# Attention, gated MLP and eight experts on one core: filler matmuls in the first batch's attention, low halves moved from GpSimd to VectorE, and the experts' seven products in another order

### What is the reference?

```python
# attention: q, k, v are [2, 8, 576, 64]
q_d, k_d, v_d = means over groups of 4 positions (144 positions)
out_up    = repeat(softmax(q_d k_d^T / 8) v_d, 4)
out_local = softmax(where(|i - j| < 4, q k^T / 8, -1e9)) v
x = (out_up + out_local) as [1152, 512]
# gated MLP: w_gate, w_val [512, 1536], w_out [1536, 512]
x = (silu(x @ w_gate) * (x @ w_val)) @ w_out
# experts: w_gate [512, 8], w1 [8, 512, 1024], w2 [8, 1024, 512]
P = exp(x @ w_gate - max)
8 times: P /= P.sum(1); P /= P.sum(0); P *= N / E
out = sum_e P[:, e:e+1] * (relu(x @ w1[e]) @ w2[e])
```

### Which lines change?

It has four parts. (1) `KEEP = 2`: for the units 2 to 13 of the first batch (12 units) `unit_transpose` runs two matmuls of the bf16 identity by itself, 512 columns wide, into the bank that the transposes are about to write, and waits for `e_ready` only behind them. (2) The four low halves that POOL made are made by DVE, one at the end of each of the steps 8 to 11. (3) In the experts, the order is P1, P2, P6, P5, P7, P3, P4; B11 and B21 lie together (`SB1`, two parts), B22 alone; the banks of A and C change places from group to group (`a_bank`); a third gathered copy, `p5`, is made by ACT, and ACT itself writes the block C21, so that DVE adds three times per group, not five. (4) The routing's steps are placed anew.

```diff
-SUMS_UP, SUMS_SEEN = (12, 16, 20, 24), (13, 17, 20, 25)
+SUMS_UP, SUMS_SEEN = (15, 17, 20, 22), (16, 19, 20, 23)
+def a_bank(g):
+    return 2 * (g % 2)
...
 # POOL
-for n in range(SLOTS):
-    pool.wait_ge(w_hi, n + 1)
-    nc.gpsimd.tensor_tensor(ring_lo[:, n, :], raw[:, n, :], ring_hi[:, n, :].bitcast(F32),
-                            ALU.subtract).then_inc(w_ready, 1)
...
 # DVE, first batch, end of step s
+if W_STEP < s <= W_STEP + SLOTS:
+    chunk(s - W_STEP - 1, CH)
...
 # PE, unit_transpose(u)
-pe.wait_ge(e_ready, u + 1)
 pe.wait_ge(setup, len(OFFSETS) + 3)
 if before(u) is not None:
     pe.wait_ge(pt_ready, before(u) + 1)
+if b == 0 and u >= 2:
+    for _ in range(KEEP):
+        nc.tensor.matmul(ps[:, bank(u) + T_BANK, :], ident_b[:],
+                         ident_b[:].unsqueeze(1).to_broadcast([P, 4, P]), start=True, stop=True)
+pe.wait_ge(e_ready, u + 1)
...
 # PE, expert, group g, as it now stands (routing's calls left out)
+a, b = a_bank(g), 2 - a_bank(g)
+multiply(a, w1_part(SB1, P), x_quarter(0, 0), True)            # waits w1_ready 1, c11_done
+multiply(b, w1_part(SB1 + W2X, P), x_quarter(1, 0), True)      # c21_done; expert 0: y_out
+multiply(a, w1_part(ST2, P), s_quarter(0), False)              # w1_ready 2, p1_copied
+multiply(D_BANK, w1_part(ST1, P), x_quarter(0, 1), True)       # c12_done, w1_ready 3; expert 0: s_ready 8
+multiply(a, w1_part(ST3, P), s_quarter(1), False)              # u2_copied
+multiply(D_BANK, w1_part(SB22, P), s_quarter(2), False)        # w1_ready 4, p5_copied
+multiply(a, w1_part(ST4, P), x_quarter(1, 1), False)           # w_ready, c22_done
...
 # ACT, group g, as it now stands
+p1 <- banks a             # product 1 done
+w2_hi, w1_b1              # w1_b1: product 2 done
+u2 <- banks a             # product 3 done
+w1_t2
+p5 <- bank D              # product 4 done
+w1_t13, w1_b22            # products 5 and 6 done
+h2 (C21) <- banks a       # product 7 done
+w1_t4
...
 # DVE, route_step: largest_logit 4 -> 5, top_logit 6 -> 9, shift_logits 9 -> 12, first rows 11 -> 13
 # PE, route_step: top_logits_row 5 -> 6, spread_top 7 -> 9
```

More of the change, by code:

```diff
@@ L146, in build @@
         u2 = put("u2", [P, 2, MC])
+        p5 = put("p5", [P, 2, MC])
         later = at[0]
@@ L292, in build @@
         WARM_FIRST, WARM = 3, (2, 2)
+        KEEP = 2
         START, PERIOD = 4, 5
@@ L603, in w1_raw, with w1_b1 @@
                 return raw[:, slot, :].rearrange("p (k h m) -> p k h m", k=KD, h=2)
-            def w1_b11(c, slot, product):
-                w1_hi_part(c, 0, 0, w1_slot(SB11), w1_raw(slot)[:, 0:2, 0, :], product)
+            def w1_b1(c, slot, product):
+                w1_hi_part(c, 0, 0, w1_slot(SB1, 2), w1_raw(slot)[:, :, 0, :], product)
             def w1_t2(c, product):
@@ L651, in expert @@
                         act.wait_ge(c11_done, e * G + g)
[L652 to L656, removed]
+                    nc.scalar.copy(p1[:], banks(a_bank(g))).then_inc(p1_copied, 1)
                     act.wait_ge(w_load[(2 * g + 1) % SLOTS], e * 32 + 16 * ((FIRST_E + 2 * g + 1) // SLOTS + 1))
                     nc.scalar.copy(w2_hi[:, g, :], raw[:, (2 * g + 1) % SLOTS, :]).then_inc(w2_hi_ready, 1)
+                    if g < G - 1:
+                        act.wait_ge(w_load[slot], e * 32 + 16 * ((FIRST_E + 2 * (g + 1)) // SLOTS + 1))
+                        w1_b1(c, slot, base + 2)
                     if routing and g == 0:
@@ L666, in expert @@
                     if g or not routing:
[L667 to L671, removed]
+                        act.wait_ge(c12_done, e * G + g)
+                    nc.scalar.copy(u2[:], banks(a_bank(g))).then_inc(u2_copied, 1)
                     if g < G - 1:
                         w1_t2(c, None)
-                        w1_t13(c, base + 4)
-                        w1_b2(c, slot, base + 6)
-                        w1_t4(c, base + 7)
+                    act.wait_ge(product_done, base + 4)
+                    if g or not routing:
+                        act.wait_ge(c22_done, e * G + g)
+                    nc.scalar.copy(p5[:], banks(D_BANK)).then_inc(p5_copied, 1)
+                    if g < G - 1:
+                        w1_t13(c, base + 5)
+                        w1_b22(c, slot, base + 6)
+                        if routing and g == 1:
+                            act.wait_ge(logits_shifted, 1)
+                            nc.scalar.activation(probs[:], probs[:], ACT.Exp).then_inc(probs_exp, 1)
                     else:
@@ L682, in expert @@
                         tile_hi(e, 1, 0, NF2)
+                    act.wait_ge(product_done, base + 7)
+                    nc.scalar.copy(tokens(h2[:, 2 * g, :], 1), banks(a_bank(g))).then_inc(c21_done, 1)
+                    if g < G - 1:
+                        w1_t4(c, None)
                 for idx in range(2, NTT):
@@ L1448, in expert @@
                         pe.wait_ge(s_ready, 6)
+                    pe.wait_ge(w1_ready, now * 4 + 2)
                     pe.wait_ge(p1_copied, now + 1)
-                    multiply(A_BANK, w1_part(ST2, P), s_quarter(0), False)
+                    multiply(a, w1_part(ST2, P), s_quarter(0), False)
                     if routing:
@@ L1456, in expert @@
                         pe.wait_ge(s_ready, 8)
+                    pe.wait_ge(w1_ready, now * 4 + 3)
                     multiply(D_BANK, w1_part(ST1, P), x_quarter(0, 1), True)
@@ L1469, in expert @@
                     pe.wait_ge(w_ready, e * CH_E + (FIRST_E + 2 * g + 1))
-                    pe.wait_ge(c22_begun, now + 1)
-                    multiply(C_BANK, w1_part(ST4, P), x_quarter(1, 1), False)
+                    pe.wait_ge(c22_done, now + 1)
+                    multiply(a, w1_part(ST4, P), x_quarter(1, 1), False)
                     if routing:
```

102 lines of the change are left out of this document (45 added, 57 removed).

### What did one profiled run look like?

The page is one execution under the profiler, slowest core; times in us unless marked ns, Lnnn a source line. Parts: engine busy times, 40 slices in busy tenths (PEclk is TensorE's granted clock), DMA queues, the critical chain, the costliest instruction groups (busy, mean ns, idle before and its releaser), DMA issues.

```text
span 1103.1 us, 17767 instructions
## 1 busy us (share of the span) xinstructions
PE 1088.6 (99%) x6970; PEld 999.8 (91%) x6970; DVE 644.3 (58%) x1112; ACT 375.8 (34%) x607; POOL 34.4 (3%) x36
## 2 busy tenths in 40 slices
PE   8989999999999999999999999999999999999998
PEld 5879999999998988998998899899889889989987
DVE  5676665556558875664475375557437636644742
ACT  2336664344324431332242142223223313322321
POOL 3440000000000000000000000000000000000000
PEclk7569999999999999999999999999999999999999
DMA  7353112222230210120030021012002101200111
GB/s 185 111 181 87 64 43 68 77 77 67 72 109 21 77 39 20 58 77 20 19 106 27 0 85 48 19 53 80 19 19 76 39 18 57 76 19 19 38 38 48
DMA packets 30225, 64.98 MB, mean 59 GB/s; under 512 B 12396, under 2 KB 14700, under 8 KB 30188
## 3 DMA queue, kind: packets, MB, share of 16 engines
q1 hardware_dynamic: 30188, 64.47, 18.8%
HBM read 62.10 MB, written 2.36 MB: 58 GB/s over the span
## 4 chain that ended last, share of the span: by engine, by line
PE 95%; DVE 3%; DMA 1%; issue 1%; ACT 1%; SPq 0%; DVEq 0%
PE ps L1140 56%; PE ps L1420 31%; PE ps L1212 2%; PE ps L1167 2%; PE ps L1181 1%; PE ps L1217 1%; DMA kt<-kT 1%; PE ps L1229 1%; PE ps L1161 1%; PE ps L1192 0%; DVE w_lo L707 0%; DVE x_lo L707 0%; DVE xf L904 0%; SPq L343 0%; DVE h L1074 0%
## 5 line engine op out<-in xcount | busy, mean ns | idle before, releaser
L1140 PE MATMUL ps<-w_hi,h_hi 128*128 128x512 f32 x576 | 224.4, 390 | 0.0
L1140 PE MATMUL ps<-w_lo,h_hi 128*128 128x512 f32 x576 | 224.2, 389 | 0.0
L1140 PE MATMUL ps<-w_hi,h_lo 128*128 128x512 f32 x576 | 224.2, 389 | 0.0
L642 ACT ACTIVATE h_hi<-h 128x1024 fp32r<-128x1024 f32 (+1 forms) x80 | 77.2, 975 | 253.7 <-PE ps L1140 218.2
L1020 DVE SCALAR_TENSOR_TENSOR acc<-ps,prob_e,acc 128x512 f32<-128x512 f32 x63 | 47.3, 750 | 190.6 <-PE ps L1140 190.6
L1420 PE MATMUL ps<-x_hi,w_hi 128*128 128x288 f32 x512 | 151.2, 295 | 1.0 <-DVE x_lo L707 1.0
L1420 PE MATMUL ps<-x_hi,w_lo 128*128 128x288 f32 x512 | 150.8, 294 | 0.0
L1420 PE MATMUL ps<-x_lo,w_hi 128*128 128x288 f32 x512 | 150.6, 294 | 0.0
L1140 PEld LDWEIGHTS ps<-w_hi,h_lo 128*128 128x128 f32 x576 | 108.1, 188 | 22.4
L1140 PEld LDWEIGHTS ps<-w_lo,h_hi 128*128 128x128 f32 x576 | 108.1, 188 | 22.2
L1140 PEld LDWEIGHTS ps<-w_hi,h_hi 128*128 128x128 f32 x576 | 108.1, 188 | 22.0
(11 more groups left out here) (133 smaller groups left out, 1757.7 us busy)
## 6 DMA issues: line engine op xcount, KB each, us to landing
raw<-w SPq DMA_DIRECT2D x64, 512.0 KB, 3.5
raw<-w_up SPq DMA_DIRECT2D x24, 512.0 KB, 3.6
raw<-w_out SPq DMA_DIRECT2D x16, 384.0 KB, 2.9
vw<-v SPq DMA_DIRECT2D x10, 252.0 KB
qt<-qT SPq DMA_DIRECT2D x4, 576.0 KB, 5.3
kt<-kT SPq DMA_DIRECT2D x4, 576.0 KB, 6.4
v<-v SPq DMA_DIRECT2D x8, 288.0 KB
out<-acc SPq DMA_DIRECT2D x9, 256.0 KB, 2.0
```

What stands on the lines that cost most here:

```text
L642: nc.scalar.activation(h2_hi[:, idx % 2, f0:f1, :], h2[:, f0:f1, t * P:(t + 1) * P], ACT.Relu).then_inc(h2_hi_ready, 1)
L1140: done = nc.tensor.matmul(dst, a, b, start=first and n == 0, stop=last and n == len(terms) - 1)
```

### How long did it take before?

| | us |
|---|---|
| three runs: median (lowest to highest) | 1106.4 (1105.56 to 1106.45) |
| the profiled execution's own time | 1104.89 |
| its span, first to last instruction | 1103.1 |
| PE busy | 1088.6 (99%) |
| PE weight loads busy | 999.8 (91%) |
| DVE / ACT / POOL busy | 644.3 / 375.8 / 34.4 |
| mean granted TensorE clock | 0.975 of full |

### What was predicted before the run?

PE, 99% busy, bounds the kernel, with time only in its early waits and halved clock. Attention 8.3 us (11.8 - 2.5 - 1.0) plus expert 0's 0.3 gives 8.6 off 1104.9: 1096.3, or 1097.5 on the runs' scale; range 1091 to 1106.

### Faster or slower?

Run time went down by 0.61%.

The changed kernel takes 1099.64 us at the median of 8 runs (1096.05 to 1102.84); the kernel before, in the same sessions, 1106.43 us at the median of 8 (1102.59 to 1108.12). The ratio is 0.9939, with a 95% interval of 0.9919 to 0.9960: 6.8 us faster. The forecast was 1097.5, 8.9 us faster, with a range of 1091 to 1106.

What follows compares the result with a forecast made beforehand.

Steps and rivals of the forecast that it cites:

- The step at full clock: Attention, local unit's step with two fillers at full clock: 3.0 us, PE still the bound over DVE's 2.68.
- Steps 8 to 11: Attention steps with a DVE low half each: 3.9 us at full clock, DVE the bound, PE gaps of 0.9.
- The rise of the clock: Attention: PE's clock goes to full one or two steps after the first fillers (about 20 us), at 26 us.
- the prediction's own 36%: Share lost at half clock in the attention, 5.35 us a step against 3.4; assumed 7 us there lose 2.5.
- The stretch from step 3 to the first MLP matmul: Attention, from step 3's scores (19.02) to 72.32: 53.3 us before, 11.8 less at the new pace, 8.3 after allowances.
- The stall: Attention: POOL's 6.97 us and PE's 3.44 us wait go; 1 us (0 to 3) allowed for POOL's pooled sums.
- The order of the products: Experts' loop: new order costs 0, each reader having 0.63 us of slack or more.
- D: Rival, experts: a reader comes later than its 0.63 us of slack; 14 lost, 8.6 gained, 1112 us; chance 0.06.
- Expert 0: Routing waits of PE: 2.4 us before, 2.1 after, all at P5; 0.3 gained (loss of 1 to gain of 1.5).
- C: Rival, attention: clock does not rise at all, fillers are pure work; 7.1 us slower, 1113.5; chance 0.10.
- B: Rival, attention: clock goes up and down, half the time at each level; 3.9 us gained, 1102.5; chance 0.17.
- A: Rival, attention: clock stays up through steps 8 to 11, POOL's sum falls between DVE's subtractions; 1094 us; chance 0.20.

Runs made afterwards that it cites:

- e1: Kernel before with the 24 fillers alone; POOL keeps the low halves, experts as before: 1101.1 us, ratio 0.9959.
- e2: Kernel before with the four low halves moved to DVE alone, no fillers: 1102.9 us, ratio 0.9969.
- e4: Kernel before with only the new order of products and of the routing; no fillers, POOL's low halves as before: 1105.2 us, ratio 0.9989.
- e5: Changed kernel, but in expert 0 the last two parts of x are rounded and their low halves made earlier: 1096.1 us, ratio 0.9911 to before.
- e9: Changed kernel with two matmuls of ones by ones in expert 0's 1.9 us wait: 1096.1 us, ratio 0.9927 to before.
- e6: Changed kernel with four fillers a unit instead of two: 1096.2 us, ratio 0.9917 to before.
- e7: Changed kernel with one filler a unit instead of two: 1098.7 us, ratio 0.9933 to before.
- e3: Kernel before with both the fillers and DVE's low halves, experts as before: 1100.3 us, ratio 0.9930.
- e10: e8 with four fillers instead of two for units 7 to 11: 1091.7 us, ratio 0.9886 to before.
- e8: e5 plus six fillers ahead of the scores of unit 2 and five ahead of the transposes of unit 1: 1091.8 us, ratio 0.9877 to before.

### Why was the prediction right, and where its sizes were off?

**The bound and the mechanism: right.** Time was to be had from the clock in the first attention batch, by fillers that PE could hide only at full clock: e1 shows this by itself. e2 shows that the low halves on DVE gain time too, though not by the wait alone; e4 shows the experts' part to be small.

**The step at full clock: 3.0 forecast, 2.79 measured.** The pieces overlap more than I let them. At half clock 5.35 was forecast for a local step; the 5.47 measured is for one with the longer pooled values. Two fillers take 0.83 us at half clock (two starts, 32.57 to 33.40) and 0.44 at full (44.59 to 45.03), so 0.45 and 0.23 each were right to a tenth. Steps 8 to 11: 3.9 forecast, 3.81 measured in three of them, with DVE the bound, as said, and 5.02 in the one that met POOL.

**The rise of the clock: the term that was mis-sized.** "I expect the rise one or two steps after the first fillers ... at 26". In the profiled execution it came at 40.2, after four steps with fillers. Between 26 and 40.2 us the work ran at half clock: by the prediction's own 36%, 14.2 x 0.36 = 5.1 us lost. The prediction had allowed 7 us of half clock later on, and only 3.4 came, so 1.3 us of that 2.5 came back. In all, the forecast had some 14 us of the stretch at half clock (7 until 26 us, and 7 more), and 23.5 came. In other executions with fillers the rise came at 23.5 (e5), 25.8 (e1), 28.7 (e9), 34.5 (e6), 37.4 (e7) and 40.0 us (e3); the forecast was inside what happens, but near its lucky end. Without fillers it came later in every profile: 44.3 (e2), 53.2 (before) and 61.5 us (e4). The stretch from step 3 to the first MLP matmul gave 53.30 - (67.64 - 20.14) = 5.8 us where 11.8 - 3.5 = 8.3 were forecast, 0.6 of which lie just behind it: in the profile the way from the first MLP matmul to expert 0 is 267.87 against 268.52 us, 0.65 less. So 6.4 came of 8.3. The two terms above would have taken 3.8, so some 1.9 us came back in shorter steps; that is not worked out further. With the start, expert 0 and the other experts (below), 5.8 + 0.65 - 1.1 - 0.15 - 0.2 = 5.0 us, the difference of the two spans.

**The start.** I counted from step 3 and took its start (19.02) as given. After, it is at 20.14, 1.1 us later, since the clock fell at 16.3 instead of 19.1, before the first filler and by nothing that was changed. The two executions differ there by luck: in e4, without fillers, step 3 starts at 20.44, and in e1, with them, at 18.43.

**The stall: gone in this profile, but the term for POOL was too small.** "POOL's 6.97 us are gone, and with them the 3.44 us." The allowance of 1 us for POOL's pooled sums was used here: 1.48 against 0.40 in one row, a step of 5.02 us against 3.81. But this is the mildest case of nine. In each of the other eight profiles with the low halves on DVE (e2, e3, e5 to e10) one of these steps meets the sums and takes 5.97 to 7.32 us, 2.2 to 3.5 over 3.81, and PE's longest wait for the exponentials is 1.4 to 4.2 us. The prediction's range for this was 0 to 3. So moving the low halves put another, shorter meeting with POOL in the stall's place: the DVE step with the stall took 8.32 us before, from maximum to maximum.

**The order of the products: right at 0.** 44.53 against 44.50 us per expert, 0.2 us over seven experts; PE waits nowhere in the loop of experts, and D did not happen.

**Expert 0: right in the wait, wrong behind it.** "P5's wait becomes 2.1 us": 1.93. The waits for the maximum and for the column sum went, as said. What was not foreseen is that four short waits joined into one of 1.9 us can let the clock fall: expert 0 then takes 104.61 us, 1.5 more than without the fall (e4, e9), which turns a gain of 1.36 into a loss of 0.15. The forecast of a gain of 0.3 us lies in between by chance. I had written that every fall in the trace came with PE waiting, and did not apply it here. Read closely, that holds for one fall of three: the one at 56.6 us came in the wait of 3.44, those at 8.8 and 19.1 us came 1.1 and 1.7 us behind the end of a wait of 1.69 and 1.36.

**Rivals.** C, slower by 7 us, did not come in any of the 53 runs with fillers: their clocks are 0.983 and up, against 0.981 and down in all runs without. B (1102.5) is nearly as near to the measured 1099.6 as the forecast (1097.5) is, and in half-clock time nearer: it had 7 and some 20 us of the stretch, the forecast 14, and 23.5 came. That the number is close owes something to luck; after the first fillers the profiled clock rose, fell once more and rose again ahead of the MLP, where the forecast had one rise and B several. A's time (1094) was not reached by the changed kernel, whose best run took 1096.05 us; the first variant with a median under it is e8, which took away the early fall. The page's rule behind B, the Trainium skill, "TensorE: Matmul & The Clock Gate", section "Part 4: PE-mode transpose", is neither confirmed nor refuted: no run varied the transposes.

### What carries over to other kernels?

Where a profile shows an engine busy and its clock at half, look for the first wait after which it fell, and fill that wait: six and five early fillers (e8) brought some 4 us more on top of two in each later step, which had brought about 5 (e1). Filler matmuls belong ahead of a wait, in idle time. Where there is none they cost their time, 0.83 us a pair at half clock here, and 0.44 at full; count them at both levels. When work moves off an engine, look for what else that engine does to the one that takes the work: here POOL's pooled sums held DVE after the move too. And when several short waits are joined into one, price what the clock does behind it, not only the wait.

### What did the runs show that was not expected?

- A DVE subtraction with both inputs in SBUF can be held through several POOL instructions in a row: 8.33 us in e1, starting within four of POOL's that took 9.25 us, and ending 0.27 us behind the last. In the kernel before it was 4.79 us. In both, POOL's low halves followed each other without a gap. Between its two pooled sums POOL pauses for 0.08 us, and there DVE gets in: in e10 the low half ends 1.1 us behind the first sum, and the second sum is held in turn.
- The rise of the clock is spread from 23 to 40 us over executions of kernels with the same or like fillers, and the time of the changed kernel over 7 us (1096.05 to 1102.84). The kernel before is spread too: over 4 us in the 17 runs beside the first experiments (1103.94 to 1107.99), and over 5 to 6 us in each of the other sessions (1101.95 to 1108.39 in all). One execution tells little: it takes the clock of each run beside its time.
- With the clock wholly at full in the attention (e10's profiled execution, 1091.79 us), the time is no better than with two falls (e8's, 1090.54): there DVE, at 3.8 us a step and held by POOL, has become the bound.
